# Attention with V as the stationary operand, the mask in spare score rows, and a pair's value matmuls head by head

### Which function is being tuned?

```python
# q, k, v: (4 batches, 8 heads, 576 positions, 64), float32
scores = q @ k.transpose(0, 1, 3, 2) / 8
mask = (np.arange(576)[:, None] // 64) >= (np.arange(576)[None, :] // 64)
scores = np.where(mask, scores, -1e9)
attn = np.exp(scores - scores.max(-1, keepdims=True))
attn = attn / (attn.sum(-1, keepdims=True) + 1e-9)
x = (attn @ v).transpose(0, 2, 1, 3).reshape(4, 576, 512)
# then, unchanged by this change:
u = x + real(fft(fft(x, axis=1), axis=2))
x = u + relu(layer_norm(u) @ w1a) @ w2a        # 512 -> 2048 -> 512
u = x + (x.transpose(0, 2, 1) @ U @ V).transpose(0, 2, 1)
out = u + relu(u @ w1b) @ w2b
```

### Which lines change?

V becomes the stationary operand: for each head, 64 columns of V against up to 320 columns of transposed probabilities, eight float32 matmuls a head instead of fifteen, into two PSUM banks with head 0 in partitions 0 to 63 and head 1 in 64 to 127. All value matmuls of a pair stand in one block in PE's order, head 0 and then head 1, after the third score unit of the next pair. The product is transposed: ACT copies it to SBUF, PE transposes it back with five transposes a pair, and DVE scales a whole pair in two operations. The units of a pair go head by head (t = 4, 3, 2, 1, 0 of head 0, with both heads in the t=0 unit, then 4, 3, 2, 1 of head 1), nine to a pair. The mask moves into rows 64 to 127 of a second contraction that was already there for the residual of K, and the residual of Q into the first; a DMA copies Q's rounded part for it. The mask matmul is gone. Transposed probabilities of a whole pair are kept, with unused blocks cleared once. Transposes of several tiles are grouped, four groups a head, moved by ACT and DVE in turn. The second MLP weights are loaded after the attention.

```diff
-ORDER = (4, 0, 3, 1, 2)
+PT_STEP = S - P
+SPLIT_COL = HD + 2 * P
...
+        SCORE_UNITS = ((4, 0), (3, 0), (2, 0), (1, 0), (0, 0), (4, 1), (3, 1), (2, 1), (1, 1))
+        SCORE_BANK = (0, 2, 3, 0, 1, 2, 0, 1, 2)
+
+        BANK_FREE = (-1, 0, 0, 1, 1, 3, 4, 5, 6)
...
+        def pe_scores(pe, p, n):
+            t, h = SCORE_UNITS[n]
...
+            if UNITS * p + BANK_FREE[n] > 0:
+                pe.wait_ge(exp_done, UNITS * p + BANK_FREE[n])
...
+                for i, (c, d) in enumerate(halves):
+                    for q, k in ((q_both, k_both), (q_mask, k_mask)):
+                        m = nc.tensor.matmul(psum[first + i][:, 0:d - c], q[:, s, h, a:a + P], k[:, s, h, c:d],
+                                             start=q is q_both, stop=q is q_mask)
             m.then_inc(s_done, 1)
...
-                m = nc.tensor.matmul(dst[:, w - a - HD:w - a], mask_rows[:, :], mask_cols[:, :],
-                                     start=False, stop=True)
...
+        def pe_transposes(pe, p, h, g):
+            bank = probT_ps[g % 2]
+            if g == 0:
+                if p or h:
+                    pe.wait_ge(evA, 4 * p + 2 * h)
+            elif g == 1:
+                if p or h:
+                    pe.wait_ge(evB, 4 * p + 2 * h)
+            elif h:
+                pe.wait_ge(evA if g == 2 else evB, 4 * p + 3)
+            elif p:
+                pe.wait_ge(norm_done, 2 * p + g - 3)
+            else:
+                pe.wait_ge(evA if g == 2 else evB, 1)
+            pe.wait_ge(exp_done, UNITS * p + 5 * h + (1, 2, 4, 4)[g])
...
+        def pe_values(pe, p):
+            s = p % 2
+            pe.wait_ge(load_v[s], 16 * (p // 2 + 1))
+            pe.wait_ge(evA, 4 * p + 4)
+            pe.wait_ge(evB, 4 * p + 4)
+            if p:
+                pe.wait_ge(out_evac, p)
+            for h in range(2):
+                for bank, (a, b) in enumerate(((0, SPLIT_COL), (SPLIT_COL, S))):
+                    for j in range((3, NT)[bank]):
+                        q = max(a, P * j)
+                        m = nc.tensor.matmul(out_ps[bank][HD * h:HD * h + HD, q - a:b - a],
+                                             v_sb[:, s, j, HD * h:HD * h + HD],
+                                             probT[:, h, PT_STEP * j + q:PT_STEP * j + b],
+                                             start=j == 0, stop=j == (2, 4)[bank])
             m.then_inc(pv_done, 1)
...
+        def pe_out_rows(pe, p):
+            pe.wait_ge(out_evac, p + 1)
+            pe.wait_ge(evA, 4 * p + 5 if p < PAIRS - 1 else 4 * p + 4)
+            for t in range(1, NT):
+                m = nc.tensor.transpose(probT_ps[0][:, P * t - P:P * t], out_t[:, tile_start(t):tile_start(t) + P],
+                                        ident[:, :])
+            m.then_inc(ot_done, 1)
+            pe.wait_ge(evB, 4 * p + 5 if p < PAIRS - 1 else 4 * p + 4)
+            nc.tensor.transpose(probT_ps[1][0:HD, 0:P], out_t[:, 0:HD], ident[:, :]).then_inc(ot_done, 1)
...
+        def act_out(act, p):
+            act.wait_ge(pv_done, p + 1)
+            if p:
+                act.wait_ge(ot_done, 2 * p)
+            nc.scalar.activation(out_t[:, 0:SPLIT_COL], out_ps[0][:, 0:SPLIT_COL], ACT.Copy)
+            nc.scalar.activation(out_t[:, SPLIT_COL:S], out_ps[1][:, 0:S - SPLIT_COL], ACT.Copy).then_inc(out_evac, 1)
...
+                for p in range(PAIRS):
+                    act_exp(act, p, 2)
+                    if p:
+                        act_out(act, p - 1)
...
+                    evacuate(act, copy, evA, p, 0, 0)
+                    act_exp(act, p, 3)
+                    act_exp(act, p, 4)
+                    act_exp(act, p, 5)
+                    evacuate(act, copy, evA, p, 0, 2)
+                    act_exp(act, p, 6)
+                    act_exp(act, p, 7)
+                    evacuate(act, copy, evA, p, 1, 0)
+                    act_exp(act, p, 8)
+                    if p < PAIRS - 1:
+                        act_exp(act, p + 1, 0)
+                    evacuate(act, copy, evA, p, 1, 2)
+                    if p < PAIRS - 1:
+                        act_exp(act, p + 1, 1)
...
+                for p in range(PAIRS):
+                    more = p < PAIRS - 1
+                    dve_max(dve, p, 2)
+                    if p:
+                        dve_recip(dve, p - 1)
+                    if more:
+                        dve_split_hi(dve, p + 1, 0)
+                    dve_max(dve, p, 3)
+                    dve_max(dve, p, 4)
+                    evacuate(dve, copy, evB, p, 0, 1)
+                    dve_max(dve, p, 5)
+                    if p:
+                        dve_normalize(dve, p - 1)
+                    dve_max(dve, p, 6)
+                    evacuate(dve, copy, evB, p, 0, 3)
+                    if more:
+                        dve_split_hi(dve, p + 1, 1)
+                    dve_max(dve, p, 7)
+                    dve_max(dve, p, 8)
+                    evacuate(dve, copy, evB, p, 1, 1)
+                    if more:
+                        dve_max(dve, p + 1, 0)
+                        dve_max(dve, p + 1, 1)
+                    evacuate(dve, copy, evB, p, 1, 3)
...
+                for p in range(PAIRS):
+                    more = p < PAIRS - 1
+                    pe_scores(pe, p, 2)
+                    if p:
+                        pe_values(pe, p - 1)
+                    pe_transposes(pe, p, 0, 0)
+                    pe_scores(pe, p, 3)
+                    pe_scores(pe, p, 4)
+                    pe_transposes(pe, p, 0, 1)
+                    pe_scores(pe, p, 5)
+                    if p:
+                        pe_out_rows(pe, p - 1)
+                    pe_transposes(pe, p, 0, 2)
+                    pe_scores(pe, p, 6)
+                    pe_transposes(pe, p, 0, 3)
+                    pe_scores(pe, p, 7)
+                    pe_transposes(pe, p, 1, 0)
+                    pe_scores(pe, p, 8)
+                    pe_transposes(pe, p, 1, 1)
+                    if more:
+                        pe_scores(pe, p + 1, 0)
+                    pe_transposes(pe, p, 1, 2)
+                    if more:
+                        pe_scores(pe, p + 1, 1)
+                    pe_transposes(pe, p, 1, 3)
```

More of the change, by code:

```diff
@@ L41 @@
 PPB = H // 2
-UNITS = 2 * NT
+UNITS = 9
 NF = B * S // P
@@ L49 @@
 CN = CT * P
-ORDER = (4, 0, 3, 1, 2)
 SCALE = HD ** -0.5
 MASKED = -1.0e9
+PT_STEP = S - P
+PT_COLS = 4 * PT_STEP + S
+PROB_COLS = sum(HD + P * t for t in range(NT))
+SPLIT_COL = HD + 2 * P
 def tile_rows(t):
@@ L60, in tile_start, with prob_start @@
     return 0 if t == 0 else HD + P * (t - 1)
+def prob_start(t):
+    return sum(HD + P * n for n in range(t))
 def transform_tables():
@@ L165, in build @@
         passed, x_cleared = sem("passed"), sem("x_cleared")
[L166 to L170, removed]
+        small_tables, mask_in, mask_done, scaled, qk_hi, k_split, split_done = map(
+            sem, ("small_tables", "mask_in", "mask_done", "scaled", "qk_hi", "k_split", "split_done"))
+        q_copied = [[sem(f"q_copied{s}{h}") for h in range(2)] for s in range(2)]
+        const_done, zeroed, s_done, max_done, exp_done = map(
+            sem, ("const_done", "zeroed", "s_done", "max_done", "exp_done"))
+        t_done, evA, evB, pv_done, out_evac, ot_done, norm_step, norm_done = map(
+            sem, ("t_done", "evA", "evB", "pv_done", "out_evac", "ot_done", "norm_step", "norm_done"))
         fold_step, y_done, ev_even, ev_odd, nyq_done = map(
@@ L219, in score_cols @@
+        SCORE_BANK = (0, 2, 3, 0, 1, 2, 0, 1, 2)
+        BANK_FREE = (-1, 0, 0, 1, 1, 3, 4, 5, 6)
+        def score_cols(n):
+            t, _ = SCORE_UNITS[n]
+            first = SCORE_BANK[n]
             if t == NT - 1:
-                first = k % 2 * 2
-                both = scores_ps[0:rows, 512 * first:512 * first + 1024]
+                both = scores_ps[:, 512 * first:512 * first + 1024]
                 return both.rearrange("p (a c) -> p a c", a=2)[:, :, 0:S // 2]
-            first = (k % UNITS - 2) % 4
@@ L224, in score_cols @@
[L224 to L241, removed]
-            if t == 0:
[L244 to L247, removed]
-            else:
-                first = k % 2 * 2 if t == NT - 1 else (k % UNITS - 2) % 4
+            if t == 0:
+                return scores_ps[0:HD, 512 * first:512 * first + 2 * HD].rearrange("p (h c) -> p h c", h=2)
@@ new lines, in score_cols @@
+            return scores_ps[:, 512 * first:512 * first + width(t)]
+        def pe_scores(pe, p, n):
+            t, h = SCORE_UNITS[n]
+            s = p % 2
+            first = SCORE_BANK[n]
+            if t == NT - 1 or t == 0:
+                pe.wait_ge(split_done, 2 * p + (h if t else 1) + 1)
+                pe.wait_ge(q_copied[s][h if t else 1], 16 * (p // 2 + 1))
+            if t == NT - 1 and p < 2 and h == 0:
+                pe.wait_ge(mask_done, 2 * p + 2)
+            if UNITS * p + BANK_FREE[n] > 0:
```

(239 more changed lines are left out.)

153 lines of the change are left out of this document (55 added, 98 removed).

### What did one profiled run look like?

The page is one execution under the profiler, slowest core; times in us unless marked ns, Lnnn a source line. Parts: engine busy times, 40 slices in busy tenths (PEclk is TensorE's granted clock), DMA queues, the critical chain, the costliest instruction groups (busy, mean ns, idle before and its releaser), DMA issues.

```text
span 1221.6 us, 19616 instructions
## 1 busy us (share of the span) xinstructions
PE 1206.6 (99%) x6612; PEld 1040.6 (85%) x6612; DVE 444.5 (36%) x1047; ACT 498.7 (41%) x1150; POOL 696.5 (57%) x629
## 2 busy tenths in 40 slices
PE   6999999999999999999999999999999999999998
PEld 5888888887768999999999999779998999999997
DVE  5777777774435223232323221233212112121211
ACT  3454445453114433443443443344344444444432
POOL 3337657472725666565666656435665665665664
PEclk9999999999999999999999999999999999999999
DMA  5336353631101000000000013200000000000000
GB/s 167 115 113 155 122 152 105 153 114 36 48 1 43 1 1 1 1 1 1 0 0 0 0 52 131 93 1 1 27 1 1 26 1 26 0 26 0 26 1 27
DMA packets 34637, 54.08 MB, mean 44 GB/s; under 512 B 3991, under 2 KB 13209, under 8 KB 34585
## 3 DMA queue, kind: packets, MB, share of 16 engines
q1 hardware_dynamic: 34296, 51.92, 14.3%
q10 hardware_dynamic: 288, 1.48, 0.3%
HBM read 43.95 MB, written 4.72 MB: 40 GB/s over the span
## 4 chain that ended last, share of the span: by engine, by line
PE 99%; SPq 0%; DMA 0%; DVE 0%; POOL 0%; issue 0%; POOLq 0%
PE scores_ps L405 33%; PE bank L419 33%; PE bank L293 13%; PE bank L278 5%; PE scores_ps L254 4%; PE scores_ps L1029 4%; PE bank L1048 2%; PE scores_ps L434 1%; PE scores_ps L246 1%; PE bank L543 1%; PE scores_ps L543 1%; PE bank L1051 1%; PE scores_ps L257 0%; PE bank L1017 0%; PE bank L529 0%; DMA k_raw<-kT 0%
## 5 line engine op out<-in xcount | busy, mean ns | idle before, releaser
L459 POOL TENSOR_TENSOR w_lo<-w_raw,w_hi 128x512 fp32r<-128x512 f32 x192 | 249.2, 1298 | 265.9 <-ACT w_hi L455 265.9
L490 DVE SCALAR_TENSOR_TENSOR h_lo<-scores_ps,h_hi 128x384 fp32r<-128x384 f32 x192 | 107.1, 558 | 545.3 <-ACT h_hi L486 545.3
L468 POOL TENSOR_TENSOR w_lo<-w_raw,w_hi 128x512 fp32r<-128x512 f32 x192 | 248.0, 1292 | 42.4 <-ACT w_hi L464 41.2
L405 PE MATMUL scores_ps<-inT_hi,w_hi 128*128 128x384 f32 x768 | 260.6, 339 | 0.0
L405 PE MATMUL scores_ps<-inT_hi,w_lo 128*128 128x384 f32 x768 | 258.7, 337 | 0.0
L405 PE MATMUL scores_ps<-inT_lo,w_hi 128*128 128x384 f32 x768 | 257.8, 336 | 0.0
L419 PE MATMUL bank<-w_hi,h_lo 128*128 128x512 f32 x576 | 227.8, 396 | 0.0
L419 PE MATMUL bank<-w_lo,h_hi 128*128 128x512 f32 x576 | 227.4, 395 | 0.0
L419 PE MATMUL bank<-w_hi,h_hi 128*128 128x512 f32 x576 | 224.9, 390 | 0.0
L486 ACT ACTIVATE h_hi<-scores_ps 128x384 fp32r<-128x384 f32 x192 | 94.5, 492 | 265.1 <-PE scores_ps L405 265.1
L464 ACT ACTIVATE w_hi<-w_raw 128x512 fp32r<-128x512 f32 x192 | 121.1, 631 | 155.4 <-PE bank L419 155.4
(11 more groups left out here) (96 smaller groups left out, 1212.5 us busy)
## 6 DMA issues: line engine op xcount, KB each, us to landing
q_raw<-qT SPq DMA_DIRECT2D x64, 144.0 KB, 2.8
k_raw<-kT SPq DMA_DIRECT2D x64, 144.0 KB, 2.9
v_sb<-v_tiles SPq DMA_DIRECT2D x16, 320.0 KB, 2.9
w_raw<-w1a SPq DMA_DIRECT2D x16, 256.0 KB, 3.1
w_raw<-w2a SPq DMA_DIRECT2D x16, 256.0 KB, 3.5
w_raw<-w1b SPq DMA_DIRECT2D x16, 256.0 KB, 2.7
w_raw<-w2b SPq DMA_DIRECT2D x16, 256.0 KB, 3.0
out<-x_flat SPq DMA_DIRECT2D x5, 768.0 KB, 3.5
```

The source lines that it names most:

```text
L405: m = nc.tensor.matmul(hid_ps[r][:, 0:CN], a[:, r, kd, :], b[:, parity, kd, :], start=kd == 0 and b is inT_hi and a is w1_hi, stop=kd == K ...
L459: nc.gpsimd.tensor_tensor(w1_lo[:, slab % 2, :, :], w1_raw[:, slab, :, :], w1_hi[:, slab % 2, :, :].bitcast(F32), ALU.subtract).then_inc(w ...
L468: nc.gpsimd.tensor_tensor(w2_lo[:, slab % 2, :], w2_raw[:, slab, :], w2_hi[:, slab % 2, :].bitcast(F32), ALU.subtract).then_inc(w2_lo_done, 1)
L490: nc.vector.scalar_tensor_tensor(h_lo[:, slab % 2, :], hid_ps[slab % 2][:, 0:CN], 0.0, h_hi[:, slab % 2, :].bitcast(F32), ALU.max, ALU.sub ...
```

### How fast was the old version?

| what | value |
|---|---|
| median of 3 runs | 1222.63 us (1220.44 to 1222.79) |
| profiled execution, its span | 1221.6 us |
| PE busy | 1206.6 us (99%) |
| DVE / ACT / POOL busy | 444.5 (36%) / 498.7 (41%) / 696.5 (57%) us |
| chain that ended last, by engine | PE 99% |
| granted PE clock | 9 tenths or more of full speed in all 40 slices |
| attention, first load to last value matmul | 0 to about 299 us |
| Fourier stage, then both MLP stages | 299 to 378 us, then to the end |

### What was predicted before the run?

PE was taken to bound attention; a pair falls from 17.68 to about 17.2 us. Sixteen pairs at 0.5 us saved, and 2 us less for the first pair's start, give 1213 us, range 1190 to 1235.

### Did it help?

New time over old: 1.0247, so slower.

The kernel became slower: 1252.92 us median (1249.91 to 1254.62) against 1222.7, four runs each, a ratio of 1.0247 (95% interval 1.0229 to 1.0264). The first fence is the page's engine line, PE's busy tenths and granted clock in 40 slices, and the head of the chain of waits; where the chain of before was PE 99%, it is now 81%.

What follows compares the result with a forecast made beforehand.

Steps and rivals of the forecast that it cites:

- one pair, 17.2 us, times sixteen: Attention: every pair takes about 17.2 us, 0.5 us less than before, over sixteen pairs.
- cost what they did: Pipeline ends: filling and draining cost the same as before; the first pair's start saves 2 us.
- The price of a value matmul: Value block: a head's eight matmuls take 1.67 us for each of two records; a pair 6.7 us instead of 10.0.
- A line through a 64-column and a 289-column record: Value matmuls: from 0.095 and 0.283 us, records of 320, 256, 192, 64 columns take 0.309, 0.255, 0.202, 0.095 us.
- Most of PE's saving given back at the block's end: Attention after the value block: PE saves 3.0 us a pair, but DVE and ACT have run nearly dry; PE idles 2.5 us.
- the rest of the pair: Pair outside the value block: 8.0 us of PE work takes about 10.5 us at the maximum, exponential, transpose and copy pace.
- The strongest way to the other side: Attention: fifteen handovers each 0.1 us dearer add 1.5 us; pair 18.7 us, kernel 1238 us; slower overall given 0.32.

### Why was the prediction wrong?

The prediction was 1213 us, faster than before, with a range of 1190 to 1235; the kernel took 1252.92 us and is slower by 2.5%.

**The main cause of the slowdown** is a queue order that the prediction never looked at. Three times in the attention, the copies of a finished batch out of x_att are issued by SyncE behind loads that wait for GpSimd, while GpSimd's next work, folding that batch in place, waits for the copies, and the next pair's Q waits on GpSimd behind the fold. GpSimd stands for 39 us in three waits, VectorE and PE with it, and three pairs take 28.99 to 30.79 us instead of 16.04: 41.9 us. With the fold moved one pair later, and nothing else, these pairs fell to 16.0 to 16.6 us and the kernel by 41.2 us (1244.6 to 1203.44, both with the small tables ahead of the w2 loads). With the copies issued earlier instead, and the tables behind the w2 loads as the change has them, it fell by 32 us (1252.92 to 1220.64).

**A second loss of the same kind**: the small tables of the Fourier stage are loaded behind sixteen w2 loads, and that stage took 91.25 us instead of 78.87. PE stood idle for 5.9 us behind the last table, and the records after it took 5.0 us more at a low clock. With the tables first the stage took 80.4, and the kernel 8.3 us less.

**The step that failed.** The forecast took one pair, 17.2 us, times sixteen, and said that the start and the end of the pipeline "cost what they did". So every pair was taken as alike, and the loads, copies and folds as unchanged. The pair walked through was one with no batch finished behind it. The fold's wait for its copies was no term of the sum, nor was the later place of the w2 loads; the first cost 41.9 us, the second 10.9 us of the Fourier stage.

The diff does move these copies in SyncE's queue. Before, the copies of batch 0 were issued ahead of the loads that wait for GpSimd's split of pair 5. They started at 91.12 us, GpSimd ended that split at 101.45, and it began the fold without a wait:

```profile
91.12 6.15 SPq L593 DMA_DIRECT2D x_flat<-x_att  x9
...
101.52 1.26 POOL L704 TENSOR_TENSOR fold_tmp<-x_att 128x508 f32<-128x508 f32 x1
```

After the change they stand behind those loads: the split ends at 95.2 us, the copies start at 99.79, and the fold begins at 108.62. A lead of 10.3 us became a lag of 4.6.

**The price of a value matmul: right in kind, too dear.** A line through a 64-column and a 289-column record gave 6.7 us for the block; it took 5.23. In the trace of the block, records of 320, 256, 192 and 64 columns are followed by the next after 0.269, 0.216, 0.163 and 0.056 us, where the line had 0.309, 0.255, 0.202 and 0.095. The line's 0.84 ns a column was right, its 0.04 us a record was not there. Why the matmuls of the kernel before, through which the line was drawn, show such a fixed part was not tested.

**Most of PE's saving given back at the block's end: held.** Forecast were 10.5 us for the rest of the pair, with PE idle 2.5 us; measured are 10.8 (16.04 less 5.23), idle 2.3 and PE's other work 8.5 instead of 8.0. PE idles before the transposes that share banks with the output rows, before the next pair's scores and before the block, as foreseen. An undisturbed pair gained 1.64 us, not 0.5; what the mask's new place and the grouped transposes have in that was not separated.

**The strongest way to the other side: wrong mechanism.** It was named as dearer handovers that make every pair 18.7 us and the kernel 1238, which the stated range did not reach either. Undisturbed pairs took 16.04 us; the loss sits in three pairs and one stage.

With the fold a pair later and the tables first, so without the two queue stalls, the kernel took 1203.44 us, a ratio of 0.9843 (0.9826 to 0.9859) to the kernel before. So the change's arithmetic does make the kernel faster, by more than was forecast, and its queue order takes that back and more.

**Head by head costs too.** With the two heads' value matmuls in turn the block fell from 5.23 to 2.94 us, and the undisturbed pair by the same 2.29. It is no cause of the slowdown against before, but it is time that this order of the matmuls leaves unused.

### What carries over to other kernels?

Before a forecast takes one period times the count, list what happens only in some periods, and for each engine and DMA queue write down what stands ahead of it: a transfer issued behind waits of its own queue, and needed by an engine that others wait for in order, stops them all. Work that waits for a transfer (here a fold) goes where the transfer has long landed, not ahead of work that others need now, and small loads needed first go ahead of bulk loads needed later. When a large share of PE's time is saved and the kernel gets slower, look at the list of periods first, not at the mean.

### What did the runs show of the hardware?

Matmuls with 64 stationary columns in different halves of the array overlap if they are neighbours in order: 32 records of one pair took 5.23 us with the heads one after the other and 2.94 us in turn, a factor of 1.78. In turn, each head's own records of 256 columns still follow one another after 0.216 us, and the other head's start 0.036 us behind them. Even with the heads one after the other the trace shows it at the seam: head 1's first record starts at 50.67 us, among the last four of head 0, which start from 50.66 to 51.04 us. The Trainium skill, "TensorEngine Tiling (Array Packing)", Key Properties, says that different tiles can run in parallel; the run agrees, and shows that the order of issue decides whether they do.

The low clock is a cost on top of a wait. PE stood idle for 5.9 us before 343.0 us, and the granted clock was then 0.50, the lower of its two levels of 1.2 and 2.4 GHz, up to 350.0 us:

```profile
343.00:346.50 3.50, 3.50 (x7) 2.15 (x8) 0.66 (x2) 0.00 (x0) 2.93 (x8) 0.50 0.00 0
346.50:350.00 3.50, 3.50 (x8) 1.69 (x7) 0.82 (x2) 0.00 (x0) 0.23 (x2) 0.50 0.00 0
```

The 30 records from 343.0 us on took 448 ns each on average instead of 283, 5.0 us in all. In the long pair of 30.79 us PE stood idle for 13.0 us, and the clock was 0.50 from 118.8 to 122.0 us. Three transposes there took 0.90 us instead of 0.55, and from them to the next block it was 8.45 us instead of 6.92 in an undisturbed pair.
